# Local attention in blocks of 24 queries, packed in four partition quadrants

**Profiler page.** How to read it: one execution, slowest core, us unless ns; L and a number is a source line. 1 busy time by engine, 2 the same in 40 slices (tenths; PEclk the granted TensorE clock), 3 DMA queues, 4 the chain that set the end, 5 groups by cost and what they waited for, 6 DMA issues and landing times.

```text
span 907.8 us, 17669 instructions
## 1 busy us (share of the span) xinstructions
PE 873.0 (96%) x6621; PEld 585.7 (65%) x6621; DVE 504.5 (56%) x1215; ACT 469.0 (52%) x1299; POOL 104.2 (11%) x139
## 2 busy tenths in 40 slices
PE   6888799999999999999999999999999999999998
PEld 4566577877778777777788865455464554554553
DVE  5887677384585774854734747155174173371540
ACT  4787557567565564653744655164173261451540
POOL 5202323013041023320210000000000000000000
PEclk9999999999999999999999999999999999999999
DMA  9803321614302224010000400000000000000000
GB/s 262 299 24 100 98 96 31 212 52 123 120 28 76 60 69 126 27 29 15 1 2 1 186 1 1 24 13 1 35 0 12 23 0 22 13 0 23 13 1 35
DMA packets 26534, 51.09 MB, mean 56 GB/s; under 512 B 1952, under 2 KB 9312, under 8 KB 26464
## 3 DMA queue, kind: packets, MB, share of 16 engines
q1 hardware_dynamic: 26464, 50.16, 17.4%
HBM read 45.43 MB, written 4.72 MB: 55 GB/s over the span
## 4 chain that ended last, share of the span: by engine, by line
PE 84%; DVE 8%; ACT 4%; issue 2%; POOL 1%; DMA 0%; SPq 0%; DVEq 0%; ACTq 0%; POOLq 0%
PE psum L850 36%; PE psum L953 21%; PE psum L901 19%; PE psum L319 2%; PE psum L272 2%; PE psum L292 2%; DVE g_words L887 1%; PE psum L265 1%; ACT prob L384 1%; DVE region L676 1%; PE psum L311 1%; POOL prob L406 1%; DVE g_words L334 1%; DVE gs L877 1%; DVE stat L397 1%
## 5 line engine op out<-in xcount | busy, mean ns | idle before, releaser
L850 PE MATMUL psum<-xs_words,region 128*128 128x288 f16 (+1 forms) x2688 | 388.7, 303 | 10.7 <-DVE gs L877 9.7
L850 PEld LDWEIGHTS psum<-xs_words,region 128*128 128x128 f16 x2688 | 258.1, 98 | 130.9 <-DVE gs L877 12.4
L901 PE MATMUL psum<-g_words,region 128*128 128x288 f16 x1536 | 202.4, 287 | 1.4 <-DVE region L676 1.4
L953 PE MATMUL psum<-region,g_words 128*128 128x512 f16 x864 | 188.3, 379 | 0.0
L901 PEld LDWEIGHTS psum<-g_words,region 128*128 128x128 f16 x1536 | 147.7, 98 | 39.7 <-DVE region L676 1.6
L953 PEld LDWEIGHTS psum<-region,g_words 128*128 128x128 f16 x864 | 84.6, 98 | 100.1
L934 DVE TENSOR_SCALAR region<-region 128x384 f32<-128x384 f32 x96 | 34.5, 360 | 136.9 <-ACT region L925 136.9
L406 POOL TENSOR_TENSOR prob<-prob,stat 96x408 f32<-96x408 f32 (+1 forms) x80 | 65.6, 820 | 327.5 <-DVE stat L399 327.5
L925 ACT ACTIVATE region<-psum,x_scl 128x384 f32<-128x384 f32 x96 | 55.8, 581 | 62.1 <-PE psum L850 62.1
L384 ACT ACTIVATE prob<-g_words,stat 96x102 f32<-96x102 f32 x192 | 70.1, 371 | 5.8 <-DVE stat L361 5.8
L962 ACT ACTIVATE region<-psum,x_scl 128x512 f32<-128x512 f32 x18 | 12.3, 682 | 111.0 <-PE psum L953 111.0
(11 more groups left out here) (83 smaller groups left out, 738.3 us busy)
## 6 DMA issues: line engine op xcount, KB each, us to landing
x_all<-in_w_out SPq DMA_DIRECT2D x16, 512.0 KB, 8.1
x_all<-in_w_in SPq DMA_DIRECT2D x16, 512.0 KB, 5.8
region<-in_w_out SPq DMA_DIRECT2D x10, 512.0 KB, 7.6
region<-in_v_win SPq DMA_DIRECT2D x16, 306.0 KB
region<-in_k_t SPq DMA_DIRECT2D x8, 582.0 KB, 4.4
region<-in_q_t SPq DMA_DIRECT2D x16, 288.0 KB, 3.5
out<-region SPq DMA_DIRECT2D x18, 256.0 KB, 2.0
region<-in_w_in SPq DMA_DIRECT2D x8, 512.0 KB, 16.7
```

The source lines that it names most:

```text
L850: mm = pe.matmul(dst, w[:, a, f // FG, c, P * (f % FG):P * (f % FG) + P], xs[:, b, c, :], start=(c == 0 and (a, b) == (0, 0)), stop=(c == ...
L901: mm = pe.matmul(dst, w_out1_parts[:, a, d, f, :], g1[:, b, f, :], start=(f == 0 and (a, b) == (0, 0)), stop=(f == FC - 1 and (a, b) == PA ...
L953: mm = pe.matmul(dst, g2[:, b, f, P * o:P * o + P], w_out2_parts[:, a, f, :], start=(f == 0 and (a, b) == (0, 0)), stop=(f == FC - 1 and ( ...
```

**Old kernel.**

| what | value |
|---|---|
| median of 3 runs | 910.07 us (908.88 to 913.23) |
| the profiled execution, its time and its span | 909.59 us, 907.8 us |
| PE (TensorE matmul) busy | 873.0 us, 96% |
| DVE (VectorE) busy | 504.5 us, 56% |
| ACT (ScalarE) busy | 469.0 us, 52% |
| POOL (GpSimd) busy | 104.2 us, 11% |
| PE's share of the chain of waits that ended last | 84% |
| first large product of the first layer starts at | 41.65 us |
| PE busy, from the sixth fortieth of the span to the last but one | 90% or more in each |
| granted PE clock, mean | 0.998 |

**Task.**

```python
# q, k, v: (4, 8, 576, 64) float32; factor = 4, so |i - j| < 4 is kept by the mask
def _attn_ref(q, k, v):
    ...
    q_d = q.reshape(B, H, Sd, factor, D).mean(axis=3)   # k_d, v_d alike
    ...
    out_up = np.repeat(sm_attn(q_d, k_d, v_d), factor, axis=2)
    mask = np.abs(pos[:, None] - pos[None, :]) < factor
    scores = np.where(mask, scale * np.matmul(q, k.transpose(0, 1, 3, 2)), -1000000000.0)
    scores = scores - np.max(scores, axis=-1, keepdims=True)
    attn = np.exp(scores)
    attn = attn / (np.sum(attn, axis=-1, keepdims=True) + 1e-09)
    return out_up + np.matmul(attn, v)

x = _attn_ref(q, k, v)  # laid out as (2304, 512)
x = moe(x)              # h = x @ w_in (512 x 2048); (h * sigmoid(h)) @ w_out
return moe2(x)          # h = x @ w_in; elu(h) @ w_out
```

**Change tried.** The local attention of a duo is cut into 24 blocks of 24 queries with 30 keys for each head of a pair (48 score products per duo). A block's scores are written to one of four partition quadrants (partitions 0, 32, 64, 96) of PSUM, so that one instruction for the mask, one for the row maximum, one subtraction, one exponential, one row sum and one normalization serve the whole duo. The exponential writes into a band of 78 columns per group of three blocks, zero elsewhere; 12 transposes of 128x78 follow, and 16 value products of 72 queries with 78 keys. The windows of v are 78 rows instead of 102, loaded by six transfers per duo instead of one. The pooling of v after the opening moves from GpSimd to VectorE. The maximum over a tile's tokens is taken in two halves, and the plans of places are new.

```diff
+QS = 24
+KS = QS + 2 * HALO
+SUBS = 3
+QW = SUBS * QS
+KV = QW + 2 * HALO
+WINS = HALF // QW
+GROUPS = WINS // 2 * SUBS
+TURNS = DSTEPS + SETS
+TAKES = DSTEPS + WINS // 2
+QUAD = 32
...
-                for k in range(2):
-                    blk, j, t0 = place_of(i - DSTEPS, k)
-                    for h in range(2):
-                        r = slice(HD * h, HD * h + HD)
-                        mm = pe.matmul(psum[0:QB, bank + h, c0 + KW * k:c0 + KW * k + KW],
-                                       q_sb[r, par, QB * blk:QB * blk + QB],
-                                       k_sb[r, par, j, HALF * hf + t0:HALF * hf + t0 + KW],
-                                       start=True, stop=True)
+            for half in range(WINS // 2):
+                for sub in range(SUBS):
+                    g = SUBS * half + sub
+                    for j in range(2):
+                        for odd in range(2):
+                            t0 = QW * (2 * half + odd) + QS * sub
+                            qd = QUAD * (2 * j + odd)
+                            for h in range(2):
+                                r = slice(HD * h, HD * h + HD)
+                                mm = pe.matmul(psum[qd:qd + QS, bank + h, KS * g:KS * g + KS],
+                                               q_sb[r, par, HALF * j + t0:HALF * j + t0 + QS],
+                                               k_sb[r, par, j, HALF * hf + t0:HALF * hf + t0 + KS],
+                                               start=True, stop=True)
...
-                for n in range(4):
-                    tr = pe.transpose(dst[0:KW, QB * n:QB * n + QB],
-                                      prob[0:QB, s % 2, KW * n:KW * n + KW], ident[0:QB, 0:QB])
+                half, h = (n - DSTEPS) // 2, (n - DSTEPS) % 2
+                for sub in range(SUBS):
+                    g = GROUPS * h + SUBS * half + sub
+                    tr = pe.transpose(dst[0:KV, P * sub:P * sub + P], band_of(u)[:, KV * g:KV * g + KV], ident[:, :])
...
-                for k in range(2):
-                    for h in range(2):
-                        r = slice(HD * h, HD * h + HD)
-                        c = QB * (2 * h + k)
-                        mm = pe.matmul(psum[r, o_bank, c0 + QB * k:c0 + QB * k + QB],
-                                       v_loc[0:KW, par, 2 * (i - DSTEPS) + k, r],
-                                       prob_t[0:KW, s % 2, c:c + QB], start=True, stop=True)
+                for j in range(2):
+                    for odd in range(2):
+                        for h in range(2):
+                            r = slice(HD * h, HD * h + HD)
+                            qd, c0 = 2 * j + odd, QW * (2 * j + odd)
+                            mm = pe.matmul(psum[r, o_bank, c0:c0 + QW], v_loc[0:KV, par, j, 2 * half + odd, r],
+                                           turned_slot(u, DSTEPS + 2 * half + h)[0:KV, QW * qd:QW * qd + QW],
+                                           start=True, stop=True, skip_group_check=True)
...
             dve.scalar_tensor_tensor(
+                out=s_sb[:, :, :].rearrange("p (h g) c -> p h (g c)", h=2), in0=psum[:, bank:bank + 2, 0:GROUPS * KS],
+                scalar=SCALE,
+                in1=mask[:, hf:hf + GROUPS, :].rearrange("p g c -> p (g c)").unsqueeze(1).broadcast_to([P, 2, GROUPS * KS]),
+                op0=ALU.mult, op1=ALU.add).then_inc(masked, 1)
+            dve.wait_ge(masked, u + 1)
+            dve.tensor_reduce(stat_l[:, LMAX, :], s_sb[:, :, :], AX.X, ALU.max).then_inc(local_max, 1)
+            dve.wait_ge(local_max, u + 1)
+            dve.tensor_tensor(s_sb[:, :, :], s_sb[:, :, :], over_band(stat_l[:, LMAX, :]), ALU.subtract).then_inc(negmax, 1)
...
-                for n in range(4):
-                    last = act.activation(prob[0:QB, s % 2, KW * n:KW * n + KW], s_sb[0:QB, s % 2, n, :],
-                                          ACT.Exp, bias=stat[0:QB, s % 2, 0, n:n + 1],
-                                          accum_out=stat[0:QB, s % 2, 2, n:n + 1])
+                last = act.activation(band_rows(u), by_sub(s_sb[:, :, :]), ACT.Exp)
...
+                dve.tensor_reduce(total.rearrange("p (a g) -> p a g", g=SUBS), band_rows(u), AX.X,
+                                  ALU.add).then_inc(local_sum, 1)
...
+        STEADY = Plan(scores=[2, 2, 5, 12, 12, 16], stats=[2, 2, 5, 12, 12, 16], exp=[3, 4, 6, 13, 14, 17],
+                      recip=[4, 5, 7, 14, 15, 18], turn=[6, 7, 9, 10, 13, 14, 17, 18, 20, 21, 24, 25],
+                      evict=[6, 7, 9, 10, 13, 14, 17, 18, 20, 21, 24, 25], values=[12, 12, 12, 16, 23, 23, 23, 27],
+                      take=[13, 13, 13, 17, 24, 24, 24, 28], pool=[0, 8])
...
+                for w, row, n, window, at in ((0, 0, KV, 0, 0), (1, 0, QS, 0, QW), (1, QS, KV - QS, 1, 0),
+                                              (2, 0, KV - QS, 1, 2 * QS), (2, KV - QS, QS, 2, 2 * HALO), (3, 0, KV, 2, QS)):
+                    sp.dma_start(v_loc[row:row + n, par, :, w, :],
+                                 v_win[pairs_of(u, par), at:at + n, NBLK // 2 * hf + window].rearrange("j w d -> w j d")
+                                 ).then_inc(v_in[par], 16)
```

More of the change, by code:

```diff
@@ L213, in gated_kernel, with nth, scores_bank, pe_scores @@
         NSCALE = 5
-        def unit_of(base, s):
-            return base + s // STEPS, s // STEPS % 2, s % STEPS
         def pair_of(u, par, j):
             return (u >> 2) * PAIRS + 2 * par + j
[L223 to L245, removed]
-            if i < DSTEPS:
[L247 to L262, removed]
+        def nth(u, i):
+            return STEPS * u + ((i + 1) % STEPS if u < 2 else i)
+        mask_quads = s_sb[:, 0:4, :]
+        MASK_DONE = 8
+        def scores_bank(u, i):
+            return (s_banks_first if u < 2 and i == LOCAL else s_banks)[0]
+        def pe_scores(pe, u, i, hf):
+            par, bank = u % 2, scores_bank(u, i)
+            if i < DSTEPS:
+                if i == 0:
+                    pe.wait_ge(pooled, u + 1)
+                    if u >= 2:
+                        pe.wait_ge(masked, u)
+                    if u in (1, 2):
+                        pe.wait_ge(expd, nth(u - 1, DSTEPS - 1) + 1)
+                c0 = BANK // 2 * i
                 for h in range(2):
@@ L276, in pe_scores @@
-            mm.then_inc(scored, 1)
[L278 to L283, removed]
+                mm.then_inc(scored, 1)
+                return
+            if u < 2:
+                pe.wait_ge(q_in[u], 16)
+                pe.wait_ge(k_in[u], 16)
+                if u == 1:
+                    pe.wait_ge(masked, 1)
+            else:
+                pe.wait_ge(expd, nth(u, DSTEPS - 1) + 1)
@@ L284, in pe_turn, with turn_bank @@
+            mm.then_inc(scored, 1)
+        def turn_bank(u, n):
+            return h_bank1[0] if u < 2 and n % 2 else pt_bank
+        def pe_turn(pe, u, n):
+            i = min(n, LOCAL)
+            pe.wait_ge(normed, nth(u, i) + 1)
+            free = TURNS * u + n - (u < 2)
+            if free > 0:
+                pe.wait_ge(turned_sb, free)
+            dst = psum[:, turn_bank(u, n), :]
             if i < DSTEPS:
-                src = prob[0:SPH, s % 2, 0:2 * SP].rearrange("p (h k q) -> p h k q", h=2, k=2)
+                src = prob[0:SPH, i, :].rearrange("p (h k q) -> p h k q", h=2, k=2)
@@ L339, in gated_kernel @@
         POOLED_SCALE = SCALE / FACTOR ** 2
[L341 to L347, removed]
-            if i < DSTEPS:
-                raw = stat[0:SPH, s % 2, 1, 0:2]
-                dve.tensor_reduce(raw, scores_ap(s, first, SPH, SP), AX.X, ALU.max, negate=True).then_inc(raw_max, 1)
+        LMAX, LSUM, LINV = range(3)
@@ L389, in dve_recip @@
-        def dve_recip(dve, base, s, first):
-            u, par, i = unit_of(base, s)
-            rows, n = (SPH, 2) if i < DSTEPS else (QB, 4)
-            step = STEPS * u + i
-            total, inv = stat[0:rows, s % 2, 2, 0:n], stat[0:rows, s % 2, 3, 0:n]
-            dve.wait_ge(expd, step + 1)
-            if not (first and s < 2):
-                dve.wait_ge(normed, step - 1)
+            if u == 0:
+                dve.wait_ge(mask_steps, MASK_DONE)
+            dve.wait_ge(scored, nth(u, LOCAL) + 1)
@@ L429, in dve_values @@
+        def dve_values(dve, u, n):
+            par = u % 2
+            dve.wait_ge(valued, TAKES * u + max(n, DSTEPS) + 1)
+            if n < DSTEPS:
+                if n == 0 and u:
+                    dve.wait_ge(o_used, TAKES * u)
+                c0 = WINS * QW + SPH * n
+                dve.tensor_scalar(d_up[:, par, SPH * n:SPH * n + SPH], psum[:, o_bank, c0:c0 + SPH], 1.0 / FACTOR, None,
                                   ALU.mult).then_inc(o_used, 1)
                 return
-            ls = i - DSTEPS
@@ L444, in dve_values @@
-            last.then_inc(o_used, 1)
-        def pool_v(pool, base, r, j, first):
-            u, par = base + r, r % 2
-            pair = pair_of(u, par, j)
```

(147 more changed lines are left out.)

398 lines of the change are left out of this document (200 added, 198 removed).

**Effect.** The edit saved 1.4% of the run time.

The kernel became faster: 897.21 us median of 4 runs (895.8 to 898.59), against 910.58 us of the kernel before on the same chip (908.88 to 913.23). The ratio is 0.9855, 95% interval 0.9825 to 0.9886: 1.5% less, clear of the noise. The profiled execution took 895.84 us with a span of 894.1 us, 13.7 us less than the 907.8 us before.

What follows compares the result with a forecast made beforehand. The prediction took the kernel as bound by TensorE where most of the change acts: 21 us added in the full tiles, less 4 in the opening and 9 in the first two tiles, 8 us slower, 918 us, with 902 to 934 us 8 times in 10.

Steps and rivals of the forecast that it cites:

- The price of the small products: Local scores on TensorE: 96 records of 30 columns at 28 ns take 2.7 us per duo, 1.4 us more than before.
- The 1.75 us per duo: Full tiles on TensorE: added score product and transpose time per duo, 21 us over their 12 duos.
- strongest rival: Local scores: alternating small products run near 16 ns, 1.5 us per duo; 903 us. Faster by over 0.5% had chance 0.28.
- The transposes and the local value products: Local attention on TensorE: 128-column transposes add 0.33 us per duo; value products keep their streamed columns, no change.
- The opening: Before the first hidden product: one softmax per duo saves some 4 us, bounded by the arrival of the weights.
- The first two tiles: TensorE's waits there: one exponential per duo replaces twelve on ScalarE; 9 us back, net of the first tile's added products.

**Why the prediction was wrong.**

It said 918 us, 8 us slower, within 902 to 934 us, with a chance of 0.28 for faster; the kernel took 897.21 us, 13.4 us less than before. The main cause of the outcome is that the fourfold number of score products costs TensorE nothing: 96 small records take 0.93 us per duo, where 2.7 us were forecast and the 24 old ones took 1.3 us. With no cost against them, the waits of TensorE that went away in the opening, the first tile and the odd tiles became the result.

- **The price of the small products: wrong, and it decided the sign.** The prediction took 28 ns per matmul record of 30 columns, 2.7 us per duo instead of 1.3, because "96 products with their own weight loads hardly shrink fully". (A duo is the unit of the attention's work: two pairs of heads, half of the sequence.) The changed kernel shows 9.7 ns, 0.4 us less per duo than the 24 records they replace. That is below even the pure scaling by columns (16 ns), and the yardstick was itself no product in one place: the old products alternate between two halves of the contraction rows, the new ones between these halves and four partition quadrants of the result. With the same products reordered so that all of one partition quadrant and one half of the rows follow each other, the group took 2.17 us (22.6 ns) and the kernel 915.93 us; with the halves alternating and the quadrants in blocks 1.21 us and 901.93 us (a single run). So my 28 ns lay nearer to an order that the kernel doesn't have. The 1.75 us per duo were forecast as 21 us over the 12 duos of the full tiles; the even tiles, which have no other losses, became 0.02 to 0.16 us shorter. The prediction had named this as its strongest rival (products that alternate between halves and quadrants run near 16 ns; 903 us), so the mechanism was seen and the wrong side of it taken.
- **What this rests on.** The Trainium skill, "TensorE: Matmul & The Clock Gate", section "Part 3: Packing small matmuls — row/col tiling", says that matmuls at different tile positions run concurrently in the same array; the three orders here agree in direction (22.6, 12.6 and 9.7 ns). They don't isolate it for the halves: each half writes a PSUM bank of its own, so banks alternate with halves in all of these kernels. The Trainium skill, on the same page, section "Back-to-back issue gap", gives an issue floor of about 25 ns for up to 64 columns; the records of products in one place took 22.6 ns, near it, and the interleaved ones 9.7 ns, far below it.
- **The transposes and the local value products: right.** 0.33 us more per duo were forecast for 128 columns instead of 96. Three of them take 0.33 us, as four did, and there are four groups for three. The score products' 0.4 us pay for it. The local value products were forecast as unchanged; a duo's 24 records took 1.2 us and its 32 shorter ones take 1.3 us.
- **The opening: direction right, size not resolved.** I gave 4 us; the first hidden product starts 1.4 us earlier (40.29 against 41.65 us), and in profiles of kernels with the opening of the kernel before it started anywhere from 41.56 to 43.80 us. The last instruction of the weights' maximum starts at 33.77 us instead of 34.50 us. The prediction had the arrival of the weights as the bound; in the changed kernel's trace VectorE waits 3.9 us there for the value products of the attention and never for a chunk of the first weights. What an opening without these waits would give wasn't tried.
- **The first two tiles: 9 us forecast, 7.5 + 1.3 = 8.8 us measured, partly by luck and not by the reason given.** The 9 us were net of the first tile's own added products, 2 duos at 1.75 us, so 12.5 us of waits were to go; the products cost nothing and 8.8 us came. I named ScalarE's small exponentials. Merging four into one per step in the kernel before saved 3.8 us in all, but left its first tile at 76.42 us against 75.97 us. In the packed form the single exponential is needed (with twelve again the kernel took 919.67 us, and every tile with attention beside it was longer), but in the old form it did not shorten the first tile. What it takes is both the packed form and the earlier start of its steps: 68.44 us. Started two places later the packed kernel takes 73.71 us there; the old three-step form started two places earlier takes 84.88 us, because its steps stand in line with the weight splits on VectorE and the granted clock falls (0.50 from 85 to 90 us). With GpSimd's local normalizations cut to one column the old first tile was 1.7 us shorter.
- **The odd tiles 3 and 5: not in the sum at all.** I took all full tiles for bound by TensorE, from one stretch that was (TensorE busy for 59.99 of 60 us). Tiles 1, 3 and 5 took 62.00, 62.45 and 61.47 us against 59.15 to 60.08 us of the even ones, and became 4.5 us shorter in all. Two of GpSimd's three additions for the pooling of v taken out of the kernel before shortened them by 2.9 us in all, and shorter normalizations on GpSimd alone by 3.4 us, so most of this is GpSimd's work; the pooling is on VectorE in the changed kernel and GpSimd's busy time in tile 1 fell from 14.48 to 4.38 us. How the rest (1.7 us) divides among VectorE's fewer instructions and the new plan wasn't separated.

So the gains were forecast as 13 us and came as 13.8 us in the traces, by parts that miss and cancel: the opening gave 2.6 us less than forecast, tiles 3 and 5 gave 3.3 us that were not in the sum. The cost was forecast as 21 us and came as none.

**What to carry to other kernels.**

Before pricing many small matmuls, look at where consecutive ones lie: measured here for 64x24 by 30-column products in float32, the same work costs 22.6 ns per record in one place, 12.6 ns between two halves, 9.7 ns over eight places (two halves by four quadrants), by loop order alone. Test every kind of tile for being bound, not one: a stretch at 59.99 of 60 us said nothing of its neighbours, which lost 2 us each. And fewer passes through the engines are worth most together with a new start of the work: in the first tile the packed form at the old start gave 2.3 us, the old form at the new start lost 8.9 us, and both together gave 7.5 us.

**What the hardware showed that I had not expected.**

- Eight places are not eight times faster than one: 22.6 to 9.7 ns is a factor of 2.3, of which the halves give 1.8. What limits the last step isn't shown, nor how much of the 1.8 is due to the two PSUM banks that go with the halves.
- GpSimd and VectorE prolong each other, and in the pairs shown here it is the one that starts later that is prolonged. GpSimd's normalization of 96x408 took 0.86 us by itself and 1.82 us when it began 0.15 us behind a weight split of VectorE, which kept its 1.25 us. VectorE's gate took 0.45 us by itself and 0.74 us when it began 0.24 us behind a normalization of 72x288, which kept its 0.66 us. From the timeline of the kernel before:

```profile
86.45 0.86 POOL L406 TENSOR_TENSOR prob<-prob,stat 96x408 f32<-96x408 f32 x1 [3.87 <-DVE stat L399]
103.17 1.82 POOL L406 TENSOR_TENSOR prob<-prob,stat 96x408 f32<-96x408 f32 x1 [4.88 <-DVE stat L399]
130.14 0.66 POOL L406 TENSOR_TENSOR prob<-prob,stat 72x288 f32<-72x288 f32 x1 [9.15 <-DVE stat L399]
```

```profile
103.02 1.25 DVE L676 SCALAR_TENSOR_TENSOR region<-x_all,w_scl,region 128x1024 f16<-128x1024 f32 x1
130.38 0.74 DVE L887 SCALAR_TENSOR_TENSOR g_words<-gs,g_words 128x288 f16<-128x288 f32 x1
134.93 0.45 DVE L887 SCALAR_TENSOR_TENSOR g_words<-gs,g_words 128x288 f16<-128x288 f32 x1
```

  The mean of that gate fell from 554 to 479 ns with the change. The Trainium skill, "SBUF — State Buffer", section "SBUF: two separate sides", says that a VectorE instruction with two SBUF inputs and a GpSimd instruction that reads SBUF take a shared port pair in turn, the first to start for its whole length. That agrees in kind. In size the gate is 0.29 us longer while 0.42 us of the normalization lie behind its start, and the long normalization is 0.96 us longer while 1.10 us of the split do.
- TensorE's clock fell in tile 0 of the kernel before, after a stretch in which TensorE was busy for 2.04 of 4 us: the granted clock was 0.50 (1.2 GHz instead of 2.4) from 76 to 78 us. In the profiled execution of the changed kernel the granted clock is 1.00 in both halves of tile 0.

```profile
70.00:74.00 4.00, 2.04 (x24) 1.47 (x23) 3.67 (x11) 2.43 (x10) 1.80 (x2) 1.00 0.12 13
74.00:76.00 2.00, 2.00 (x20) 1.31 (x17) 1.41 (x3) 2.00 (x4) 0.48 (x1) 0.65 0.73 237
76.00:78.00 2.00, 2.00 (x12) 1.47 (x11) 1.97 (x4) 0.58 (x3) 0.00 (x0) 0.50 0.05 15
```
